# Router logits in the bodies of attention, the reciprocals' product on GpSimd, the last two masks on VectorE

## The chip, the cores and the metric

One core of a Trainium2 chip runs the whole program. Its engines are TensorE (matrix products, transposes), VectorE, ScalarE, GpSimd and SyncE, each with a queue of its own that runs in order; they wait for one another by semaphores, and DMA queues move data between HBM, the on-chip SBUF and back. TensorE writes PSUM only. The metric is the device time of one launch in microseconds, the median of several runs. In the profile the engines are PE, DVE, ACT, POOL and SP, and PEclk is the clock granted to TensorE: 1.00 is 2.4 GHz, 0.50 is 1.2 GHz.

## The reference

Attention that keeps the 32 largest scores of each row, then a mixture of eight experts, of which each token takes two:

```python
scores = scale * np.matmul(q, k.transpose(0, 1, 3, 2))      # 4 batches, 8 heads, 576 tokens, 64 features
kth = np.partition(scores, -32, axis=-1)[..., -32:-31]
attn = np.exp(np.where(scores >= kth, scores, -1e9) - max)   # then / (sum + 1e-9)
x = (attn @ v).transpose(0, 2, 1, 3).reshape(2304, 512)

logits = x @ w_gate                                          # 512 x 8
noisy = logits + np.log1p(np.exp(x @ w_noise)) * noise
top2 = the two largest of noisy per token, weights by softmax
out[token] += weight * (relu(x[token] @ w1[e]) @ w2[e])      # for both experts e; 512 -> 1024 -> 512
```

## The kernel before

**Attention.** Two heads form a pair; there are 16 pairs, four to a batch. A pair is worked in 9 tiles of 128 query rows by 576 keys (tile 4 spans both heads), and two pairs, 18 tiles, make a body. `bodies` writes body 0 and body 7 out and loops over the six between. Each engine runs its own version of the body, in this order for a tile s:

- TensorE transposes the masked probabilities of tile s (L627, L628), makes the scores of tile s+5 (L607, two 288-key halves, each as high and low part), and multiplies the transposed probabilities with v (L642, output 64 features and the row sum).
- ScalarE copies the transposed probabilities (L401, L402), the scores of tile s+5 (L368) and the output of tile s (`o_raw`, L408), makes the exponentials of tile s+2 (L374, L376), and rounds q and k of the next pair (L382, L385).
- VectorE works two tiles at a time, `c` from 0 to 8: eight MAX8 and six MATCH_REPLACE8 find the 32nd largest score (L448, L457, L463). After `c == 2` (for the pair before) and `c == 6` (for the first pair of the body) it runs `normalise`: add 1e-9 to the row sums (L474), reciprocal (L476), product with the nine output tiles into `o_fin` (L481).
- GpSimd makes the mask (L346) and multiplies it with the exponentials (L350), and makes the low parts of q and k (L327, L331).
- SyncE loads q, k and v two pairs ahead and stores `o_fin` to `x_dram` by four DMAs a pair, once `norm_done` says so (L287, L288). These waits stand in one queue.

**Router.** After body 7 SyncE waits for all stores and loads x as two DMAs into `xt` (L296). TensorE goes through 18 tiles of 128 tokens: four transposes into `ps_x` (L657), four matmuls with the router's weights `wr` into `ps_h` (L661, 16 columns: gate and noise); ScalarE copies between the two (`xrT`, L425). Then ScalarE takes Exp and Ln of the noise logits (L430, L432; each has its table load), and VectorE starts the routing at L502: top two, slots, tables. It ends with a table of 43 tiles of tokens.

**Experts.** 43 tiles are gathered, multiplied with the weights of their expert and scattered. The weights of expert 0 are loaded long before.

The names that the change and the steps below touch: `normalise`, `bodies`, `body` of each engine, `ps_x`, `ps_h`, `xt`, `o_rec`, `norm_done`, `x_out`, `x_in`. `ps_h` is not used in attention, nor is `ps_x`.

Of the kernel before, what the change touches and what calls it, by code (L numbers as in the profile page):

```python
# [12 lines left out]
P = 128  # L13
# [4 lines left out]
ALU = mybir.AluOpType  # L18
# [8 lines left out]
def sparse_attention_moe_kernel(  # L27
# [20 lines left out]
    MID = QT // 2  # L48
# [13 lines left out]
    MAXT = 2 * T + E - 1  # L62
    assert KREST == 64 and S % 2 == 0 and QT * P == 2 * S and 2 * HD == P
# [3 lines left out]
    with ExitStack() as ctx, ExitStack() as phase:  # L67
# [45 lines left out]
        o_rec = sb("o_rec", [P, QT, 2])  # L113
        o_fin = sb("o_fin", [P, 2, QT, HD])
        xt = sb("xt", [P, T, D])
        xrT = sb("xrT", [P, 2, DC, P])
        wr = sb("wr", [P, DC, 2 * E])
# [8 lines left out]
        soft = sb("soft", [P, T, E])  # L126
        noisy = sb("noisy", [P, T, E])
# [57 lines left out]
        logits_done = sem("logits_done")  # L185
        soft_step = sem("soft_step")
# [32 lines left out]
        def bodies(eng, body):  # L219

            body(0, True, False)
            with eng.Fori(1, ITERS - 1) as i:
                body(i, False, False)
            body(ITERS - 1, False, True)


        @block.sync
        def _(sp):
# [39 lines left out]
            def body(i, first, last):  # L268
                for u in range(2):
# [11 lines left out]
                    row = (i // 2) * S  # L281
                    col = (i % 2) * (2 * P) + u * P
                    for h in range(2):
                        cols = bass.ds(col + h * HD, HD)
                        full = x_dram[bass.ds(row + h * HD, MID * P), cols].rearrange("(c p) d -> p c d", p=P)
                        half = x_dram[bass.ds(row + (1 - h) * MID * P, HD), cols]
                        sp.dma_start(full, o_fin[:, u, h * (MID + 1):h * (MID + 1) + MID, :]).then_inc(x_out[u], 16)  # L287
                        sp.dma_start(half, o_fin[h * HD:(h + 1) * HD, u, MID, :]).then_inc(x_out[u], 16)  # L288
# [4 lines left out]
            for u in range(2):  # L293
                sp.wait_ge(x_out[u], 64 * ITERS + 1)
            for c in range(2):
                sp.dma_start(xt[:, c * T // 2:(c + 1) * T // 2, :],  # L296
                             x_dram[c * N // 2:(c + 1) * N // 2, :].rearrange("(t p) d -> p t d", p=P)).then_inc(x_in, 16)
# [3 lines left out]
        def _(pool):  # L301
# [34 lines left out]

            def body(i, first, last):
                for s in range(BODY):
                    g = BODY * i + s

# [10 lines left out]
                                            ALU.mult).then_inc(probs_ready, 1)  # L351
                    u, j = s // QT, s % QT
# [9 lines left out]

        @block.scalar
        def _(act):
            def copy_scores(g, s):
# [29 lines left out]
            def body(i, first, last):  # L395
                for s in range(BODY):
# [9 lines left out]

                    act.wait_ge(o_done, g + 1)
                    nc.scalar.activation(o_raw[:, u, j, :], ps_o[:, 0:HD + 1], ACT.Copy).then_inc(o_copied, 1)  # L408
                    if not (last and s + EXP_AHEAD >= BODY):
                        exponentials(g + EXP_AHEAD, s + EXP_AHEAD)  # L410
                    if not (last and u == 1):
# [7 lines left out]
            for t in range(T):  # L419

                act.wait_ge(xr_turned, t + 1)
                if t >= 2:

                    act.wait_ge(logits_done, t - 1)
                nc.scalar.activation(xrT[:, t % 2, :, :], ps_x[:, :].rearrange("p (c n) -> p c n", c=DC),  # L425
                                     ACT.Copy).then_inc(xr_copied, 1)

            act.wait_ge(logits_done, T)
            logits = ps_h[:, 0, 0:T * 2 * E].rearrange("p (t e) -> p t e", t=T)
            nc.scalar.activation(soft[:, :, :], logits[:, :, E:2 * E], ACT.Exp).then_inc(soft_step, 1)  # L430
            act.wait_ge(soft_step, 1)
# [7 lines left out]
        def _(dve):  # L439
            def body(i, first, last):  # L440
                for c in range(QT):
# [10 lines left out]
                    for n in range(ROUNDS - 1):  # L452
# [7 lines left out]
                        for g, r, a in lanes:  # L460
# [3 lines left out]
                                .then_inc(kth_ready if n == ROUNDS - 2 else chain[a], 1)  # L464
                    if c == 2 and not first:
# [4 lines left out]
            def normalise(i, u, first=False):  # L470
# [3 lines left out]
                nc.vector.tensor_scalar(o_rec[:, :, 0], o_raw[:, u, :, HD], 1e-9, None, ALU.add).then_inc(norm_step, 1)  # L474
                dve.wait_ge(norm_step, 2 * pair + 1)
                nc.vector.reciprocal(o_rec[:, :, 1], o_rec[:, :, 0]).then_inc(norm_step, 1)  # L476
                dve.wait_ge(norm_step, 2 * pair + 2)
                if not first:

                    dve.wait_ge(x_out[u], 64 * i + 1)  # L480
                nc.vector.tensor_tensor(o_fin[:, u, :, :], o_raw[:, u, :, 0:HD],  # L481
                                        o_rec[:, :, 1:2].to_broadcast([P, QT, HD]), ALU.mult).then_inc(norm_done, 1)
# [4 lines left out]
            normalise(ITERS - 1, 1)  # L487
# [9 lines left out]
            logits = ps_h[:, 0, 0:T * 2 * E].rearrange("p (t e) -> p t e", t=T)  # L497
            dve.wait_ge(router_in, 48)
            dve.wait_ge(consts_ready, 6)

            dve.wait_ge(soft_step, 2)
            link(nc.vector.tensor_tensor(noisy[:, :, :], soft[:, :, :], noise_sb[:, :, :], ALU.mult))  # L502
            link(nc.vector.tensor_tensor(noisy[:, :, :], noisy[:, :, :], logits[:, :, 0:E], ALU.add))
# [89 lines left out]
        def _(pe):  # L593
# [17 lines left out]

            pe.wait_ge(consts_ready, 6)
# [357 lines left out]
```

## Time and profile before

| | us |
|---|---|
| median of three runs (lowest, highest) | 1462.77 (1459.37, 1463.74) |
| the profiled execution | 1466.79 |
| its span | 1464.9 |
| attention, to the end of the last product | 761.2 |
| stores, load of x, router logits, to the first step of the routing | 827.1 |
| routing, to the first rounding of expert weights | 875.1 |
| experts, to the end of the span | 1464.9 |

Over the span TensorE is busy 1246.9 us (85%), VectorE 934.7 (64%), ScalarE 576.8 (39%), GpSimd 739.6 (50%). These shares average stages with different limits, so the stretches are to be read one by one: in attention VectorE is busy without a break, between attention and routing TensorE works alone, and in the experts TensorE again. A row of the timeline has the start, the duration, the engine, the line, the operation with its output and input, and in brackets how long the engine was idle before it and what ended that.

### The profile page before, as it was taken

To read this page: it belongs to the slowest core of one execution; us is meant where nothing else is said; L and a number is where in the kernel's file an instruction comes from. 1 tells how busy PE (TensorE), PEld (TensorE's weight loads), DVE (VectorE), ACT (ScalarE), POOL (GpSimd) and SP (SyncE) were. 2 spreads that over 40 slices of the span, in tenths; PEclk is the share of its full clock that TensorE was granted. 3 is DMA by queue.
4 is the path that set the end of the run, shared out by engine and by line. 5 is a ranking of instruction groups with operands and counts; after the bars stand their busy time and mean duration, and the time that the engine had idled before them with its cause. 6 is when DMAs were issued, how large, how long until landed. Compare 5 with 4: busy or idle time off the path is not lost. (4 is left out here: it accounts for less than half of the span.)

```text
span 1464.9 us, 20853 instructions
## 1 busy us (share of the span) xinstructions
PE 1246.9 (85%) x5832; PEld 1069.7 (73%) x5833; DVE 934.7 (64%) x1798; ACT 576.8 (39%) x1184; POOL 739.6 (50%) x587
## 2 busy tenths in 40 slices
PE   4988887798888888998856546999999989899997
PEld 3877776687777777877746545878787878778886
DVE  6999999999999999999940345142424233242221
ACT  3555455554545545455421214142324324232221
POOL 4777777867677776777630003242424234342222
PEclk9956657655656555556655558999999999999999
DMA  7311111111111111110012005442414141412110
GB/s 245 122 44 33 46 28 44 45 32 41 32 40 48 32 37 36 40 49 17 9 31 106 1 6 190 135 150 77 165 61 162 56 167 51 167 48 64 61 62 5
DMA packets 80351, 101.95 MB, mean 70 GB/s; under 512 B 47871, under 2 KB 47871, under 8 KB 80322
## 3 DMA queue, kind: packets, MB, share of 16 engines
q1 hardware_dynamic: 70002, 71.43, 15.7%
q0 software_dynamic: 10320, 30.16, 6.4%
q8 instruction: 15, 0.25, 0.1%
q14 instruction: 14, 0.11, 0.0%
HBM read 84.52 MB, written 20.71 MB: 72 GB/s over the span
## 5 line engine op out<-in xcount | busy, mean ns | idle before, releaser
L642 PE MATMUL ps_o<-vA,pT 128*128 128x65 f32 (+3 forms) x1600 | 341.1, 378 | 20.4 <-ACT pT L402 19.6
L642 PEld LDWEIGHTS ps_o<-vA,pT 128*128 128x128 f32 (+3 forms) x1600 | 300.4, 277 | 74.7 <-ACT pT L402 52.6
L346 POOL TENSOR_SCALAR probs<-scores,top 128x576 f32<-128x576 f32 x144 | 247.8, 1721 | 199.2 <-DVE top L463 166.6
L463 DVE MAX8 top<-work 128x8 f32<-128x576 f32 x432 | 304.8, 747 | 0.0
L627 PE MATMUL ps_p<-ident,probs 128*128 128x128 f32 x576 | 143.9, 397 | 85.2 <-POOL probs L350 84.8
L457 DVE MATCH_REPLACE8 work<-top,work 128x576 f32<-128x576 f32 x288 | 211.8, 743 | 0.0
L350 POOL TENSOR_TENSOR probs<-probs,expd 128x576 f32<-128x576 f32 x144 | 202.3, 1405 | 12.0
L627 PEld LDWEIGHTS ps_p<-ident,probs 128*128 128x128 f32 x576 | 92.0, 197 | 105.8 <-issue 72.0
L899 PE MATMUL ps_h<-w1h,xh 128*128 x344 | 141.0, 410 | 27.0 <-DVE xl L843 27.0
L607 PE MATMUL ps_s<-kH,qS 128*128 128x288 f32 x320 | 151.1, 475 | 12.7 <-POOL kL L331 9.4
L748 POOL DMA_INDIRECT out<-y_sb,out_rows x43 | 43.7, 1015 | 231.6 <-DVE y_sb L868 222.8
L843 DVE TENSOR_TENSOR xl<-ps_x,xh 128x512 fp32r<-128x512 f32 x43 | 29.7, 690 | 198.7 <-ACT xh L793 198.7
L868 DVE SCALAR_TENSOR_TENSOR y_sb<-ps_o,slot_weight,prev 128x512 f32<-128x512 f32 x43 | 32.2, 750 | 170.2 <-PE ps_o L925 159.8
L925 PE MATMUL ps_o<-w2h,hh 128*128 x344 | 139.4, 405 | 1.2 <-DVE hl L856 1.2
L899 PE MATMUL ps_h<-w1l,xh 128*128 x344 | 137.8, 401 | 0.0
L899 PE MATMUL ps_h<-w1h,xl 128*128 x344 | 137.6, 400 | 0.0
L925 PE MATMUL ps_o<-w2l,hh 128*128 x344 | 136.0, 395 | 0.0
L925 PE MATMUL ps_o<-w2h,hl 128*128 x344 | 135.4, 393 | 0.0
L607 PE MATMUL ps_s<-kL,qS 128*128 128x288 f32 x320 | 132.3, 416 | 0.0
L408 ACT ACTIVATE o_raw<-ps_o 128x65 f32<-128x65 f32 x144 | 32.5, 225 | 251.3 <-PE ps_o L642 251.3
L810 ACT ACTIVATE hh<-ps_s 128x512 fp32r<-128x512 f32 x86 | 46.7, 596 | 202.5 <-PE ps_s L910 202.5
L799 ACT ACTIVATE hidden<-ps_h 128x512 f32<-128x512 f32 x86 | 50.5, 595 | 187.3 <-PE ps_h L899 187.3
(130 smaller groups left out, 2101.3 us busy)
## 6 DMA issues: line engine op xcount, KB each, us to landing
raw<-w SPq DMA_DIRECT2D x16, 2048.0 KB
q_raw<-q_t SPq DMA_DIRECT2D x64, 144.0 KB, 2.8
k_raw<-k_t SPq DMA_DIRECT2D x64, 144.0 KB, 2.8
out<-zeros SPq DMA_DIRECT2D x18, 256.0 KB
xt<-x_dram SPq DMA_DIRECT2D x2, 2304.0 KB, 11.8
vA<-v SPq DMA_DIRECT2D x32, 128.0 KB, 2.2
x_dram<-o_fin SPq DMA_DIRECT2D x32, 128.0 KB, 1.9
xin<-x_dram,tile_rows POOLq DMA_INDIRECT x43, 3.4
```

What stands on the lines that cost most here:

```text
L346: nc.gpsimd.tensor_scalar(probs[:, s % PRING, :], scores[:, s % RING, :], top[:, s % RING, ROUNDS - 1, 7:8], None, ALU.is_ge).then_inc(mas ...
L350: nc.gpsimd.tensor_tensor(probs[:, s % PRING, :], probs[:, s % PRING, :], expd[:, s % PRING, :], ALU.mult).then_inc(probs_ready, 1)
L457: nc.vector.match_replace(work[:, a, :], top[:, r, n, :], scores[:, r, :] if n == 0 else work[:, a, :], LOWEST).then_inc(chain[a], 1)
L463: nc.vector.max(top[:, r, n + 1, :], work[:, a, :])\
L607: mm = nc.tensor.matmul(ps_s[:, b, 0:HALF], qS[u][h][:, s0:s0 + P], k[:, keys], start=(n == 0), stop=(n == len(parts) - 1))
L627: nc.tensor.transpose(ps_p[:, 0, c * P:(c + 1) * P], probs[:, s % PRING, c * P:(c + 1) * P], ident[:, :])
L642: mm = nc.tensor.matmul(ps_o[a:z, 0:HD + 1], pT[0:rows, s % 2, c * P + a:c * P + z], vA[u][0:rows, h, c, :], start=(c == 0), stop=(c == KB))
L748: nc.gpsimd.indirect_dma_start(out=out, out_offset=bass.IndirectOffsetOnAxis(ap=out_rows[:, u:u + 1], axis=0), in_=y_sb[:, u, :], in_offse ...
L799: nc.scalar.activation(hidden[:, b * 512:(b + 1) * 512], ps_h[:, b, :], ACT.Relu).then_inc(relu_ready, 1)
L810: nc.scalar.activation(hh[:, b * FH:(b + 1) * FH, :], ps_t[:, b, :].rearrange("p (c n) -> p c n", c=FH), ACT.Copy).then_inc(hh_ready, 1)
L899: mm = nc.tensor.matmul(ps_h[:, b, :], x[:, c, :], w, start=(c == 0 and k == 0), stop=(c == DC - 1 and k == 2))
L925: mm = nc.tensor.matmul(ps_y[:, :], x[:, f, :], w, start=(f == 0 and k == 0), stop=(f == FC - 1 and k == 2))
```

## The change

Six edits:

1. `bodies` writes out all eight bodies; no loop is left in attention.
2. VectorE's `normalise` becomes `reciprocals`: add and reciprocal only. The product runs on GpSimd, after tile 7 (for the pair before) and after tile 16, in body 7 after tile 14. Only the last pair's product stays on VectorE. `o_rec` has two halves now.
3. x is loaded batch by batch. In bodies 2, 4 and 6, behind the stores of the first pair, SyncE loads the tiles of x that are complete: 4, 5 and 4 tiles of 128 tokens (`ROUTED` = 0, 4, 9, 13, 18). In bodies 3, 5 and 7 TensorE transposes one such tile behind the attention tiles 1, 4, 7, 10 (and 13 in body 5), and makes its logits behind the next attention tile.
4. The five tiles left (`LATE`) are loaded in two parts: 384 features in body 7, behind the stores of pair 14, and the 128 features of pair 15 at the end. Their logits are summed from two PSUM areas on VectorE into `logit_sb`.
5. The last stores are divided: SyncE issues one head's two DMAs, ScalarE the other's. The Exp of the first 13 tiles' logits is taken within body 7.
6. In body 7 the mask and its product for tiles 16 and 17 are one VectorE operation each, behind its last MAX8, and ScalarE makes the exponentials of both ahead of its wait for an output.

The core of the diff:

```diff
+    ROUTED = [0] + [S * (b + 1) // P for b in range(PAIRS // PAIRS_B - 1)] + [T]
+    EARLY = ROUTED[-2]
+    LATE = T - EARLY
+    DONE = D - P
+    turn_at = {(2 * b + 3, 1 + 3 * k): t for b in range(len(ROUTED) - 2) for k, t in enumerate(range(ROUTED[b], ROUTED[b + 1]))}
+    logits_at = {(i, s + 1): t for (i, s), t in turn_at.items()}
...
-            body(0, True, False)
-            with eng.Fori(1, ITERS - 1) as i:
-                body(i, False, False)
-            body(ITERS - 1, False, True)
+            for i in range(ITERS):
+                body(i, i == 0, i == ITERS - 1)
...
+                    for h in range(1 if last and u else 2):
+                        store_x(sp, pair, h)
+                    if u == 0 and i >= 2 and i % 2 == 0:
+                        b = i // 2 - 1
+                        for w in range(2):
+                            sp.wait_ge(x_out[w], 64 * i + 1)
+                        load_x(sp, ROUTED[b], ROUTED[b + 1], 0, D)
+                    if u == 0 and last:
+                        sp.wait_ge(x_out[0], 64 * ITERS + 1)
+                        sp.wait_ge(x_out[1], 64 * (ITERS - 1) + 1)
+                        load_x(sp, EARLY, T, 0, DONE)
...
+            sp.wait_ge(x_out[1], 64 * ITERS + 1)
+            load_x(sp, EARLY, T, DONE, D)
...
+            def normalise(i, u, first=False):
+                pool.wait_ge(norm_step, 2 * (2 * i + u) + 2)
+                if not first:
+                    pool.wait_ge(x_out[u], 64 * i + 1)
+                nc.gpsimd.tensor_tensor(o_fin[:, u, :, :], o_raw[:, u, :, 0:HD],
+                                        o_rec[:, u, :, 1:2].to_broadcast([P, QT, HD]), ALU.mult).then_inc(norm_done, 1)
...
+                    if last and s >= BODY - 2:
+                        continue
...
+                    if s == 7 and not first:
+                        normalise(i - 1, 1)
+                    if s == (14 if last else 16):
+                        normalise(i, 0, first)
...
+                    if (i, s) in turn_at:
+                        t = turn_at[i, s]
+                        act.wait_ge(xr_turned, t + 1)
+                        if t >= 2:
+                            act.wait_ge(logits_done, t - 1)
+                        nc.scalar.activation(xrT[:, t % 2, :, :], ps_x[:, :].rearrange("p (c n) -> p c n", c=DC),
+                                             ACT.Copy).then_inc(xr_copied, 1)
...
+            act.wait_ge(norm_done, PAIRS)
+            store_x(act, PAIRS - 1, 1)
+            for k in range(LATE):
+                act.wait_ge(late_turned, k + 1)
+                nc.scalar.activation(xlT[:, k, 0:DC - 1, :], late_x[k % 3][:, 0:DONE].rearrange("p (c n) -> p c n", n=P),
+                                     ACT.Copy).then_inc(late_copied, 1)
...
+                    if last and c == QT - 1:
+                        for g, r, a in lanes:
...
+                            nc.vector.scalar_tensor_tensor(out=probs[:, s % PRING, :], in0=scores[:, r, :],
+                                                           scalar=top[:, r, ROUNDS - 1, 7:8], in1=expd[:, s % PRING, :],
+                                                           op0=ALU.is_ge, op1=ALU.mult).then_inc(last_ready, 1)
                     if c == 2 and not first:
-                        normalise(i - 1, 1)
+                        reciprocals(i - 1, 1)
                     if c == 6:
-                        normalise(i, 0, first)
+                        reciprocals(i, 0)
```

Where the rows of the engines move. First TensorE in body 3, which was a turn of the loop: before, the tiles of attention follow one another.

```order
L642 MATMUL ps_o<-vA,pT 128x65 x5
L622 REGISTER_ALU
L625 REGISTER_ALU
L627 MATMUL ps_p<-ident,probs 128x128 x4
L628 MATMUL ps_p<-ident,probs 64x128
L601 REGISTER_ALU
```

The same place after (tiles 1 to 3 of body 3; `xt` is x in SBUF, `xrT` its transposed copy, `wr` the router's weights):

```order
L752 MATMUL ps_o<-vA,pT 128x65 x5
L706 MATMUL ps_x<-ident,xt 128x128 x4
L737 MATMUL ps_p<-ident,probs 128x128 x4
L738 MATMUL ps_p<-ident,probs 64x128
L694 MATMUL ps_s<-kH,qS 128x288
L694 MATMUL ps_s<-kL,qS 128x288
L694 MATMUL ps_s<-kH,qS 128x288
L694 MATMUL ps_s<-kL,qS 128x288
L752 MATMUL ps_o<-vA,pT 128x65 x5
L715 MATMUL ps_h<-wr,xrT 128x16 x4
L737 MATMUL ps_p<-ident,probs 128x128 x4
```

Four transposes of x stand behind one tile's output and four router matmuls behind the next; both lie ahead of the next tile's transposes and of scores that VectorE will want.

GpSimd at the end of body 0, before (mask, product with the exponentials, low part of k):

```order
L331 TENSOR_TENSOR kL<-k_raw,kH 128x576
L346 TENSOR_SCALAR probs<-scores,top 128x576
L350 TENSOR_TENSOR probs<-probs,expd 128x576
L346 TENSOR_SCALAR probs<-scores,top 128x576
L350 TENSOR_TENSOR probs<-probs,expd 128x576
```

And after:

```order
L362 TENSOR_TENSOR kL<-k_raw,kH 128x576
L387 TENSOR_SCALAR probs<-scores,top 128x576
L391 TENSOR_TENSOR probs<-probs,expd 128x576
L374 TENSOR_TENSOR o_fin<-o_raw,o_rec 128x576
L387 TENSOR_SCALAR probs<-scores,top 128x576
L391 TENSOR_TENSOR probs<-probs,expd 128x576
```

The product for `o_fin` stands between the probabilities of tile 16 and the mask of tile 17.

ScalarE behind the last tile of attention, after (before, 18 copies `xrT` followed directly, then the two `soft`):

```order
L248 DMA x_dram<-o_fin 128x4x64
L249 DMA x_dram<-o_fin 64x64
L491 ACTIVATE xlT<-ps_x 128x384
L491 ACTIVATE xlT<-ps_s 128x384 x2
L491 ACTIVATE xlT<-ps_x 128x384
L491 ACTIVATE xlT<-ps_s 128x384
L495 ACTIVATE xlT<-ps_p 128x4x128
```

Two stores are issued ahead of all copies of transposed x.

## Rows read from the trace of the kernel before

**Rows 1.** Busy us of PE, PEld, DVE, ACT, POOL by stretch; then PEclk, DMA share.
```profile
288.00:380.00 92.00, 79.77 (x366) 70.01 (x366) 90.34 (x187) 47.86 (x116) 67.13 (x45) 0.59 0.14 38
...
472.00:563.60 91.60, 80.46 (x370) 70.76 (x369) 89.94 (x187) 47.82 (x116) 66.75 (x45) 0.57 0.14 39
...
655.60:746.00 90.40, 74.78 (x358) 65.28 (x358) 88.94 (x185) 44.26 (x108) 61.31 (x40) 0.61 0.07 17
620.00:640.00 20.00, 19.65 (x80) 17.33 (x80) 19.54 (x40) 10.89 (x27) 14.62 (x11) 0.50 0.13 30
...
780.00:822.00 42.00, 41.31 (x203) 40.91 (x202) 0.00 (x0) 10.35 (x18) 0.00 (x0) 0.50 0.00 1
```

**Rows 2.** Timeline of ScalarE at the end of attention (start us, duration us, what).
```profile
759.70 0.23 ACT L408 ACTIVATE o_raw<-ps_o 128x65 f32<-128x65 f32 x1 [2.67 <-PE ps_o L642]
...
785.00 0.60 ACT L425 ACTIVATE xrT<-ps_x 128x512 f32<-128x512 f32 x1 [1.86 <-PE ps_x L657]
787.45 0.60 ACT L425 ACTIVATE xrT<-ps_x 128x512 f32<-128x512 f32 x1 [1.86 <-PE ps_x L657]
...
825.33 1.28 ACT L432 ACT_TABLE_LOAD   x1
826.63 0.32 ACT L432 ACTIVATE soft<-soft 128x144 f32<-128x144 f32 x1
```

**Rows 3.** Timeline of VectorE, first step of the routing.
```profile
827.08 0.31 DVE L502 TENSOR_TENSOR noisy<-soft,noise_sb 128x144 f32<-128x144 f32 x1 [65.90 <-ACT soft L432]
```

**Rows 4.** Timeline of VectorE in body 3, the step of the reciprocals.
```profile
358.51 0.39 DVE L474 TENSOR_SCALAR o_rec<-o_raw 128x9 f32<-128x9 f32 x1
358.94 0.22 DVE L476 RECIPROCAL o_rec<-o_rec 128x9 f32<-128x9 f32 x1
359.29 0.76 DVE L481 TENSOR_TENSOR o_fin<-o_raw,o_rec 128x576 f32<-128x576 f32 x1
359.97 1.41 DVE L448 MAX8 top<-scores 128x8 f32<-128x576 f32 x2
```

**Rows 5.** GpSimd's group of products (count, busy us, mean ns).
```profile
L350 POOL TENSOR_TENSOR probs<-probs,expd 128x576 f32<-128x576 f32 x144 | 202.3, 1405 | 12.0
```

**Rows 6.** Timeline of TensorE in body 3.
```profile
322.68 3.00 PE L642 MATMUL ps_o<-vA,pT 128*64 128x65 f32 x20
...
331.81 1.11 PE L627 MATMUL ps_p<-ident,probs 128*128 128x128 f32 x4 [1.12 <-POOL probs L350]
...
333.98 2.58 PE L642 MATMUL ps_o<-vA,pT 128*128 128x65 f32 x10
336.49 1.12 PE L627 MATMUL ps_p<-ident,probs 128*128 128x128 f32 x4
...
342.68 0.59 PE L607 MATMUL ps_s<-kH,qS 128*128 128x288 f32 x1
...
344.74 1.90 PE L642 MATMUL ps_o<-vA,pT 128*128 128x65 f32 x10
```

**Rows 7.** Timeline, copy of the two-head tile's scores, and VectorE's start on them.
```profile
344.98 0.65 ACT L368 ACTIVATE scores<-ps_s 128x576 f32<-128x576 f32 x1 [1.17 <-PE ps_s L607]
...
348.63 1.40 DVE L448 MAX8 top<-scores 128x8 f32<-128x576 f32 x2
```

**Rows 8.** Timeline, mask of tile 16 and the stores after the last product.
```profile
750.22 1.11 PE L627 MATMUL ps_p<-ident,probs 128*128 128x128 f32 x4 [0.43 <-POOL probs L350]
...
761.21 0.38 SPq L287 DMA_DIRECT2D x_dram<-o_fin  x1
...
762.82 0.52 SPq L288 DMA_DIRECT2D x_dram<-o_fin  x1
764.66 1.04 SPq L296 DMA_DIRECT2D xt<-x_dram  x2
```

**Rows 9.** DMA issues (KB each, median us from issue to landing).
```profile
q_raw<-q_t SPq DMA_DIRECT2D x64, 144.0 KB, 2.8
...
xt<-x_dram SPq DMA_DIRECT2D x2, 2304.0 KB, 11.8
```

More of the change, by code:

```diff
@@ L116, in sparse_attention_moe_kernel @@
         xrT = sb("xrT", [P, 2, DC, P])
+        xlT = sb("xlT", [P, LATE, DC, P])
         wr = sb("wr", [P, DC, 2 * E])
@@ L126, in sparse_attention_moe_kernel @@
         soft = sb("soft", [P, T, E])
+        logit_sb = sb("logit_sb", [P, T, 2 * E])
         noisy = sb("noisy", [P, T, E])
@@ L360, in _ @@
             bodies(pool, body)
+        late_x = [ps_x, ps_s[:, 0, :], ps_s[:, 1, :]]
         @block.scalar
         def _(act):
+            logits = ps_h[:, 0, 0:T * 2 * E].rearrange("p (t e) -> p t e", t=T)
             def copy_scores(g, s):
@@ L486, in _ @@
             bodies(dve, body)
-            normalise(ITERS - 1, 1)
+            reciprocals(ITERS - 1, 1, True)
             steps = [0]
@@ L609, in make_scores, with turn_x, make_logits @@
                 mm.then_inc(scores_done, 1)
+            def turn_x(t, b):
+                pe.wait_ge(x_in, 16 * (b + 1))
+                if t:
+                    pe.wait_ge(xr_copied, t)
+                for c in range(DC):
+                    mm = nc.tensor.transpose(ps_x[:, c * P:(c + 1) * P], xt[:, t, c * P:(c + 1) * P], ident[:, :])
+                mm.then_inc(xr_turned, 1)
+            def make_logits(t):
+                if t == 0:
+                    pe.wait_ge(router_in, 48)
+                pe.wait_ge(xr_copied, t + 1)
+                for c in range(DC):
+                    mm = nc.tensor.matmul(ps_h[:, 0, t * 2 * E:(t + 1) * 2 * E], xrT[:, t % 2, c, :], wr[:, c, :],
+                                          start=(c == 0), stop=(c == DC - 1))
+                mm.then_inc(logits_done, 1)
             pe.wait_ge(consts_ready, 6)
@@ L620, in body @@
                     u, j = s // QT, s % QT
-                    pe.wait_ge(probs_ready, g + 1)
+                    if last and s >= BODY - 2:
+                        pe.wait_ge(last_ready, s - BODY + 3)
+                    else:
+                        pe.wait_ge(probs_ready, g + 1)
                     if not (first and s == 0):
@@ new lines, in _ @@
+            pe.wait_ge(x_in, 16 * (len(ROUTED) - 1))
+            for k in range(LATE + 1):
+                if k < LATE:
+                    if k >= 3:
+                        pe.wait_ge(late_copied, k - 2)
+                    for c in range(DC - 1):
+                        mm = nc.tensor.transpose(late_x[k % 3][:, c * P:(c + 1) * P], xt[:, EARLY + k, c * P:(c + 1) * P], ident[:, :])
+                    mm.then_inc(late_turned, 1)
+                if k:
+                    pe.wait_ge(late_copied, k)
+                    for c in range(DC - 1):
+                        mm = late_logits(k - 1, c, c == 0, c == DC - 2)
+                    mm.then_inc(logits_done, 1)
@@ L665, in _ @@
+            pe.wait_ge(x_in, 16 * len(ROUTED))
+            for k in range(LATE):
+                b, at = k // 4, (k % 4) * P
+                mm = nc.tensor.transpose(ps_p[:, b, at:at + P], xt[:, EARLY + k, DONE:D], ident[:, :])
+            mm.then_inc(last_turned, 1)
+            pe.wait_ge(last_copied, 2)
+            for k in range(LATE):
+                mm = late_logits(k, DC - 1, True, True)
+            mm.then_inc(rest_done, 1)
             pe.wait_ge(member_ready, 1)
```

110 lines of the change are left out of this document (63 added, 47 removed).

## The prediction

> **What bounds the kernel now.** I read the stretches first: busy time of each engine and the granted clock, one row for each two-pair body of attention and for what follows [rows 1]. In a body VectorE is busy 90.34 of 92 us, and its instructions stand back to back; it sets the pace of attention. TensorE is second: busy 79.77 us of 92 in the body from 288 us, 80.46 of 91.6 in the one from 472, so 12.2 and 11.1 us idle, at a granted clock of 0.59 and 0.57, which means mostly its lower level, 1.2 GHz. After attention nothing overlaps. The last head output is copied at 759.70, the last product ends at 761.2, four stores, a load of all of x and 18 router tiles follow, and VectorE takes up the routing at 827.08 [rows 2, 3]: 67.15 us from the end of that copy, 759.93. The routing (to 875) and the experts (to the end) are not touched, and I keep their time.
>
> **Part 1, the product of the reciprocals off VectorE.** The step costs VectorE 359.97 - 358.51 = 1.46 us: add, reciprocal, product [rows 4]. Without the product, the next MAX8 starts where the reciprocal ends, less the 0.08 us by which such starts overlap here: 359.08, so 0.57 us. That saves 0.89 us, fifteen times: 13.3. I take **13.0 us** of VectorE, since in bodies 0 and 7 the gap ahead of the product is a little shorter. The sixteenth product stays. GpSimd pays 15 products of 128x576; it never ran this one, and its nearest row is 1.405 us, VectorE's own 0.76 [rows 4, 5]. I take 1.4. GpSimd is busy 67.1 of 92 us [rows 1]; less 8 splits of q and k at 1.4 that is 3.1 a tile. For two tiles it has the 9.9 us that VectorE takes for them (91.9 us a body less two steps of 1.46, over nine), and needs 6.2, with a split 7.6, with the product too 9.0: it fits. Queued behind the product at tile 16 is the mask of tile 17, 1.4 us later; TensorE then still has 4.68 us of tile 16 to do, which hides it. If the product cost 2.8 us it would just not fit at tile 7, and about 1 us might be lost in a body. SyncE's stores now wait for GpSimd, and the loads of q and k queue behind them; they are wanted some three tiles later, about 14 us by 4.68 a tile, against 2.1 us of stores and 2.8 us of landing. With the batch load ahead of them (1.3 MB, about 4 us by the rate of the old load, below) it is 9: hidden.
>
> **Part 2, 13 router tiles inside attention.** A router tile took TensorE 787.45 - 785.00 = 2.45 us at 1.2 GHz, by ScalarE's copies behind it [rows 2]. Bodies 3, 5 and 7 get 4, 5 and 4 of them: 9.8, 12.3 and 9.8 us. What TensorE has free at 1.2 GHz: a tile of attention takes 336.49 - 331.81, with a wait ahead of the first only, so 4.68 us [rows 6]. The tile that spans both heads has 4 more score matmuls at 2.06 / 8 = 0.26 us and 3.00 instead of 2.58 us of output, 1.4 more. A body is 18 x 4.68 + 2 x 1.4 = 87.0 us. VectorE's body falls from 91.9, the length of those stretches, to 90.1. So at 1.2 GHz throughout TensorE would need 96.8, 99.3 and 96.8 us for 90.1: it becomes the bound in three bodies, short by 6.7, 9.2 and 6.7. Two things cover that. Scores lie ready before VectorE wants them: those of the two-head tile were copied at 345.63 and wanted at 348.63, 3.0 us, which is the smallest of the bodies [rows 7]. And TensorE is not at 1.2 GHz throughout: 0.57 means 14% of the time at 2.4 GHz. With its stretches of full clock it needs 80.46 us of real time, and 80.46 + 12.3 = 92.8 against 90.1, or 79.77 + 9.8 = 89.6: about even, but bunched in the first two thirds of a body. Bounds: nothing lost if the clock stays as it was; at 1.2 GHz throughout, 6.7 + 9.2 + 6.7 = 22.6, less a margin of 3 to 4 and up to 3.1 each that bodies 4 and 6 win back, 13 to 15 us. A row speaks for the cold side: from 620 to 640 TensorE was busy 19.65 of 20 us and stayed at 0.50, and from 780 to 822, on just these router tiles, 41.31 of 42 at 0.50. I take **6 us** of VectorE waiting, 2 in each of bodies 3 and 7 and the rest in and after 5.
>
> The Trainium skill's page TensorE: Matmul & The Clock Gate (Part 1, What's actually happening) says that a throttled clock is the default and that sustained activity releases it. By that rule more work would buy full clock and the loss would be nil. The two rows of 0.50 under a full load do not bear it out for this mix, so it is a rival and not the forecast.
>
> **Part 3, the end of attention.** The last two masks as one VectorE operation each: nearest rows 0.76 (VectorE's product over the same 576 elements) and 3.1 (GpSimd's two steps, above). TensorE came to tile 16 at 749.8 and waited 0.43 us for its mask [rows 8]; a mask of 0.76 is done before that, one of 3.1 as late as now. I take the first, 0.4 us. TensorE may arrive late at the last tiles from body 7's router work: 1 to 3 us more, I take 1.5. So the last copy of attention comes earlier by 13.0 - 6 + 0.4 - 1.5 = **6 us**, between 13.4 earlier and 5 later (15 us of waits, 3 at the last tiles).
>
> **Part 4, after the last copy (call it 0).** Add, reciprocal, product: 1.25. The stores are halved between two queues, 0.96 instead of 2.13 us of issue (761.21 to 763.34), then 1.32 to the last landing (764.66) [rows 8]: 3.5. The load of the last 128 features of 5 tiles is 320 KB; landing took 2.8 us for 144 KB and 11.8 for 2304 [rows 9]; I take 3.7 with issue: data at 7.2. Beside that TensorE does 384 features of 5 tiles, loaded earlier: transposes and logits are 3/4 of 2.45, 9.2 us. But ScalarE copies nothing before it has issued its stores at 2.2, so the first logits start at 2.9, two transposes being done: 2.9 + 9.2 - 2 x 0.68 = 10.7. That is later than the data. Then 5 transposes at a fourth of 0.9 and their landing (1.3), two copies of 0.60 and 0.25, 5 matmuls at a fourth of 1.55 (2.0), to 15.0; the sum on VectorE 0.3, Exp as Ln 0.32, table load 1.28, Ln 0.32, 0.2 of semaphores [rows 2]: **17.4 us** instead of 67.15, so 49.8 saved. If the small load were as slow as 11.8, data at 15.3 and 22 us in all; if ScalarE's stores held nothing up, 16. VectorE's copy of the early logits and the early Exp lie ahead of this and cost nothing.
>
> **Sum.** 1466.79 (the profiled execution; span 1464.9) - 49.8 - 6 = 1411.0. The median of the three runs, 1462.77, is 4.0 below the profiled one; on it 1407.
>
> **The rivals**, on the median.
> 1. The clock keeps or adds full-clock stretches, TensorE loses nothing: 13.4 instead of 6, **1399.6**. For it: in the sum of real time above the 4-tile bodies fit. Against: the cold rows under full load.
> 2. TensorE stays at 1.2 GHz in the loaded bodies and becomes the bound: VectorE's 13 us are eaten, attention ends 0 to 5 us later, **1413 to 1418**. For it: body 5 ran at 0.57 with 11.1 us idle, and is to take 12.3 [rows 1]. Against: every body had at least some full clock.
> 3. Slower than before: the bodies are now written out eight times instead of looped, and each engine must be fed 108 tiles of straight-line code more. It decides from 55.8 / 108 = 0.52 us a tile, which would give **over 1467**. Against: body 7, straight-line already, keeps VectorE busy 88.94 of 90.4 us, as do the looped ones [rows 1]. The skill's page Runtime: NRT & Kernel Launch (Instruction fetch mechanics) has straight-line code fetched ahead and mostly hidden; no wait in this trace shows otherwise.
> 4. The early load doesn't do its work: x of a batch lands late and TensorE, in order, holds tiles of attention behind it. Each of three batches has some 15 us from the product at tile 16 to its first transpose and needs 9; if it needed 20, 5 us each: near 1422.
>
> **How the numbers follow.** Forecast (a part of the 13 us lost to TensorE, 1402 to 1412) 0.47; rival 1, 0.23; rival 2, 0.22; rival 4, 0.05; rival 3, 0.03. Predicted 1407. The range takes in rivals 1 and 2 and the bounds of part 4, with the spread of the three runs (4 us) about them, 4 us to the good side and 3 to the bad: 1396 to 1421. Faster by over 0.3% (about what a measurement of this kernel can tell from no change) 0.96, within it 0.01, slower 0.03.
>
> **What would show it.** Right: VectorE's groups lose 15 products; its MAX8 on scores waits a few us in all for score copies, in bodies 3, 5, 7 only; 17 us from the last copy of attention to the first routing step; the granted clock in bodies 3, 5, 7 at or below 0.6. Wrong: no such waits and the last pair of MAX8 13 us earlier (rival 1); waits of 10 us and more at 0.50 (rival 2); idle of VectorE with no releaser, evenly over the tiles (rival 3); TensorE's transposes of x waiting for their load (rival 4); experts that last other than 590 us.

## The result and the profile after

The changed kernel takes 1398.28 us (median of 4 runs, 1394.15 to 1399.62) against 1463.26 us before (4 runs): ratio 0.9555, 95% interval 0.9537 to 0.9573. In a later comparison on one chip it was 1400.68 against 1464.57, ratio 0.9575 (0.9551 to 0.9599). So it is 64 to 65 us faster; forecast were 56, with 1396 to 1421 as the range. It came out at the price of the first rival, 1399.6; that it came so close is partly chance, as the experts show below.

The stages, from the profiled executions (the end of attention is the end of the last output copy; the routing starts with the first step on `noisy`):

| us | before | before, second profile | after | after, second profile |
|---|---|---|---|---|
| start of VectorE's last pair of tiles | 737.46 | 737.62 | 724.45 | 724.63 |
| from there to the end of attention | 22.47 | 22.47 | 23.42 | 21.97 |
| from there to the routing | 67.15 | 67.41 | 18.01 | 18.00 |
| routing | 48.04 | 48.05 | 48.04 | 48.04 |
| experts | 589.8 | 589.2 | 584.0 | 583.3 |
| span | 1464.9 | 1464.7 | 1397.9 | 1395.9 |

Three things moved: VectorE's part of attention by 13.0 us, the stage between attention and routing by 49.1, and the experts, which nobody touched, by 6.

**Attention.** VectorE's timeline after, the step of the reciprocals in body 3, against [rows 4]:

```profile
353.63 0.40 DVE L555 TENSOR_SCALAR o_rec<-o_raw 128x9 f32<-128x9 f32 x1
354.06 0.21 DVE L557 RECIPROCAL o_rec<-o_rec 128x9 f32<-128x9 f32 x1
354.19 1.41 DVE L518 MAX8 top<-scores 128x8 f32<-128x576 f32 x2
```

The next MAX8 starts 0.56 us behind the add; it was 1.46. VectorE's last pair of tiles starts here, before and after (the second fence also has the first step of the routing, which answers to [rows 3]):

```profile
737.46 1.41 DVE L448 MAX8 top<-scores 128x8 f32<-128x576 f32 x2
```

```profile
724.45 1.41 DVE L518 MAX8 top<-scores 128x8 f32<-128x576 f32 x2
...
765.88 0.31 DVE L589 TENSOR_TENSOR noisy<-soft,noise_sb 128x144 f32<-128x144 f32 x1 [2.04 <-ACT soft L502]
```

737.46 - 724.45 = 13.01 us. Behind the first tiles the profile names no wait of VectorE for a score copy; its largest loss in attention is 0.35 us in body 3, between two of its own instructions. GpSimd's group of the new products (it answers to [rows 5]) shows 1.16 us each, less than the 1.4 taken:

```profile
L374 POOL TENSOR_TENSOR o_fin<-o_raw,o_rec 128x576 f32<-128x576 f32 x15 | 17.4, 1157 | 0.0
```

Bodies 3, 5 and 7 after, by stretch, with the columns of [rows 1]:

```profile
283.50:374.00 90.50, 80.37 (x417) 71.14 (x417) 88.77 (x186) 49.91 (x120) 69.48 (x47) 0.67 0.20 51
...
464.00:554.20 90.20, 83.60 (x435) 74.23 (x435) 88.82 (x186) 51.09 (x122) 69.53 (x47) 0.66 0.21 55
...
644.30:734.40 90.10, 79.54 (x406) 70.42 (x405) 88.72 (x186) 46.33 (x113) 64.66 (x43) 0.65 0.16 39
```

TensorE ran 417 and 435 matmul records here where it had 366 and 370, and yet its busy time is 80.37 and 83.60 us against 79.77 and 80.46. The column to look at is PEclk: 0.67, 0.66 and 0.65 where before it was 0.59, 0.57 and 0.61. The margin of the scores did shrink. Its smallest value is in body 5, for the two-head tile: ScalarE's copy ended at 522.52, and VectorE started on that pair of tiles 1.40 us later, where [rows 7] had 3.0. (In the second profile after, the smallest value of bodies 1 to 7 is 2.5.)

```profile
521.87 0.65 ACT L417 ACTIVATE scores<-ps_s 128x576 f32<-128x576 f32 x1 [1.16 <-PE ps_s L694]
...
523.92 1.41 DVE L518 MAX8 top<-scores 128x8 f32<-128x576 f32 x2
```

**The end.** ScalarE and then TensorE behind the last output copy; the rows of ScalarE answer to [rows 2], the two stores among them to those of [rows 8]:

```profile
747.64 0.23 ACT L461 ACTIVATE o_raw<-ps_o 128x65 f32<-128x65 f32 x1 [2.67 <-PE ps_o L752]
749.14 0.47 ACTq L248 DMA_DIRECT2D x_dram<-o_fin  x1
749.64 0.54 ACTq L249 DMA_DIRECT2D x_dram<-o_fin  x1
750.52 0.49 ACT L491 ACTIVATE xlT<-ps_x 128x384 f32<-128x384 f32 x1 [2.65 <-issue]
```

```profile
751.06 1.46 PE L766 MATMUL ps_h<-wr,xlT 128*128 128x16 f32 x6 [1.99 <-ACT xlT L491]
...
759.08 1.31 PE L787 MATMUL ps_p<-ident,xt 128*128 128x128 f32 x5
761.25 2.32 PE L766 MATMUL ps_h<-wr,xlT 128*128 128x16 f32 x10 [0.86 <-ACT xlT L497]
```

ScalarE issues its two stores (749.14 to 750.18) and only then copies; TensorE, with two tiles transposed, waits 1.99 us for that first copy. The last five transposes (759.08) follow the matmuls without a wait for their data: the load of 320 KB, in the DMA view of this stretch, landed 3.1 us after its issue at 752.28, 3.7 us before it was wanted.

```profile
xt<-x_dram SPq DMA_DIRECT2D x1, 320.0 KB, 3.1
```

### The profile page after: what moved, and what is told of

It is laid out like the page before. It is cut to its first block and busy times, and to the rows that moved or that the text cites. A ratio compares the mean times of both kernels' runs of the same rounds, so it can differ in the third digit from the quotient of the medians.

```text
span 1397.9 us, 19886 instructions
## 1 busy us (share of the span) xinstructions
PE 1218.6 (87%) x5832; PEld 1043.7 (75%) x5833; DVE 926.4 (66%) x1787; ACT 575.5 (41%) x1187; POOL 751.4 (54%) x598
## 5 line engine op out<-in xcount | busy, mean ns | idle before, releaser
L752 PE MATMUL ps_o<-vA,pT 128*128 128x65 f32 (+3 forms) x1600 | 327.6, 366 | 27.6 <-ACT pT L451 27.3
L752 PEld LDWEIGHTS ps_o<-vA,pT 128*128 128x128 f32 (+3 forms) x1600 | 288.6, 267 | 79.8 <-ACT pT L451 61.9
L387 POOL TENSOR_SCALAR probs<-scores,top 128x576 f32<-128x576 f32 x142 | 244.6, 1722 | 166.9 <-DVE top L533 114.3
L391 POOL TENSOR_TENSOR probs<-probs,expd 128x576 f32<-128x576 f32 x142 | 199.7, 1407 | 11.9
L737 PE MATMUL ps_p<-ident,probs 128*128 128x128 f32 x576 | 140.2, 388 | 61.9 <-POOL probs L391 61.4
L1028 PE MATMUL ps_h<-w1h,xh 128*128 x344 | 142.2, 413 | 24.8 <-DVE xl L972 24.8
L694 PE MATMUL ps_s<-kH,qS 128*128 128x288 f32 x320 | 148.3, 467 | 12.8 <-POOL kL L362 9.4
L694 PE MATMUL ps_s<-kL,qS 128*128 128x288 f32 x320 | 129.5, 408 | 0.0
```

Source lines behind the costliest of these rows:

```text
L387: nc.gpsimd.tensor_scalar(probs[:, s % PRING, :], scores[:, s % RING, :], top[:, s % RING, ROUNDS - 1, 7:8], None, ALU.is_ge).then_inc(mas ...
L391: nc.gpsimd.tensor_tensor(probs[:, s % PRING, :], probs[:, s % PRING, :], expd[:, s % PRING, :], ALU.mult).then_inc(probs_ready, 1)
L694: mm = nc.tensor.matmul(ps_s[:, b, 0:HALF], qS[u][h][:, s0:s0 + P], k[:, keys], start=(n == 0), stop=(n == len(parts) - 1))
L737: nc.tensor.transpose(ps_p[:, 0, c * P:(c + 1) * P], probs[:, s % PRING, c * P:(c + 1) * P], ident[:, :])
L752: mm = nc.tensor.matmul(ps_o[a:z, 0:HD + 1], pT[0:rows, s % 2, c * P + a:c * P + z], vA[u][0:rows, h, c, :], start=(c == 0), stop=(c == KB))
L1028: mm = nc.tensor.matmul(ps_h[:, b, :], x[:, c, :], w, start=(c == 0 and k == 0), stop=(c == DC - 1 and k == 2))
```

## Experiments

Two theories stood against each other. Mine, on record: VectorE's 13 us are partly lost, since TensorE at 1.2 GHz has no room for the router tiles. The rival: VectorE alone sets the pace of attention before and after, and TensorE's room is larger than its time at 1.2 GHz says. All comparisons with before are medians of runs on the same chip.

**Straight-line bodies alone**, in the kernel before:

```diff
-            body(0, True, False)
-            with eng.Fori(1, ITERS - 1) as i:
-                body(i, False, False)
-            body(ITERS - 1, False, True)
+            for i in range(ITERS):
+                body(i, i == 0, i == ITERS - 1)
```

> The kernel before with one edit: all eight bodies written out, no loop. Theory A (straight-line code neither costs nor gives): VectorE's two-tile period stays 9.89 us, its step of the reciprocals falls from 1.46 to about 1.35 us as in bodies 0 and 7, so 1 to 1.5 us less in attention, 1461 to 1463. Rival B (code has to be fetched, and waits for it): VectorE idle with no releaser, several us a body, 1470 or more. Rival C (the loop's branches cost, and writing it out is part of the 65 us gained): 5 us or more off, below 1458.

Measured: 1457.66 us (9 runs) against 1461.85 (12 runs), ratio 0.9973 (0.9956 to 0.9989). VectorE's last pair starts at 736.30, 1.16 us sooner, and its timeline in body 3 shows where:

```profile
358.20 0.39 DVE L472 TENSOR_SCALAR o_rec<-o_raw 128x9 f32<-128x9 f32 x1
358.62 0.21 DVE L474 RECIPROCAL o_rec<-o_rec 128x9 f32<-128x9 f32 x1
358.87 0.76 DVE L479 TENSOR_TENSOR o_fin<-o_raw,o_rec 128x576 f32<-128x576 f32 x1
359.54 1.41 DVE L446 MAX8 top<-scores 128x8 f32<-128x576 f32 x2
```

The step is 1.34 us here and was 1.46; the gap between reciprocal and product is 0.04 instead of 0.13. The two-tile period is 9.89 us in both. The profile is that of theory A, and rival B is out: no new waits. The median, though, is 4.2 us lower and so outside theory A's 1461 to 1463, and below the 1458 of rival C. Up to the routing the profile explains 1.3 us of it; the rest of the difference between the profiles lies in the experts, 584.7 us against 589.8, which no edit touched and which vary from run to run (below).

**The product alone on GpSimd**, in the kernel before, loop kept:

```diff
+                    if s == 7 and not first:
+                        normalise(i - 1, 1)
+                    if s == (14 if last else 16):
+                        normalise(i, 0, first)
...
-                        normalise(i - 1, 1)
+                        reciprocals(i - 1, 1)
-                        normalise(i, 0, first)
+                        reciprocals(i, 0)
```

> The kernel before with one edit: 15 of the 16 products of the reciprocals on GpSimd, loop kept, router at the end. Theory A (VectorE alone sets the pace of attention): 15 x 0.87 = 13.0 us off, about 1450, last MAX8 pair 13 us earlier, GpSimd's product near 1.4 us. Rival B (part of it turns into waits for scores or probabilities, since TensorE at 1.2 GHz needs 87 of 90 us): less than 10 us off, MAX8 on scores waits. Rival C: GpSimd's product is much longer than 1.4 us and delays masks.

Measured: 1450.28 us against 1461.85, ratio 0.9924 (0.9896 to 0.9952), 11.6 us. The last pair starts at 725.32, 12.1 us sooner, with no wait for scores, and GpSimd's product took 1.16 us. So A, the product being worth 12.1 and the rest of the 13.0 coming from the code without the loop.

**The product back on VectorE**, in the changed kernel (the reverse edit):

```diff
-                    if s == 7 and not first:
-                        normalise(i - 1, 1)
-                    if s == (14 if last else 16):
-                        normalise(i, 0, first)
...
-                        reciprocals(i, 0)
+                        reciprocals(i, 0, first)
...
-                if end:
-                    dve.wait_ge(norm_step, 2 * pair + 2)
+                dve.wait_ge(norm_step, 2 * pair + 2)
+                if not first:
                     dve.wait_ge(x_out[u], 64 * i + 1)
```

> The changed kernel with the product of the reciprocals back on VectorE, all else kept. Theory A (in the changed kernel too VectorE sets the pace and TensorE's router work is covered): 13 us slower than the changed kernel, about 1411. Rival B (TensorE with its router work is near the bound, so VectorE's gain is worth less there): 5 to 9 us slower, 1404 to 1407.

Measured: 1408.60 us, ratio to before 0.9640 (0.9605 to 0.9674). The median lies between the numbers of the two theories; the stages decide. The last pair starts at 736.47. This is the cleanest row of the study: straight-line code without router work had it at 736.30, and with the 13 router tiles in attention it is 736.47. The 0.17 us between them are there from the start: the first pair of tiles began at 13.73 in the one profile and at 13.98 in the other. **The router tiles cost VectorE nothing that can be measured.** From 736.47 to 724.45 the product is worth 12.0 us, with router work beside it as much as without.

**The masks of tiles 16 and 17 back on GpSimd**, in the changed kernel:

```diff
-                    if last and s >= BODY - 2:
-                        continue
...
-                    if last and c == QT - 1:
-                        for g, r, a in lanes:
...
-                            nc.vector.scalar_tensor_tensor(out=probs[:, s % PRING, :], in0=scores[:, r, :],
...
-                    if last and s >= BODY - 2:
-                        pe.wait_ge(last_ready, s - BODY + 3)
-                    else:
-                        pe.wait_ge(probs_ready, g + 1)
+                    pe.wait_ge(probs_ready, g + 1)
```

> The changed kernel with the masks and products of tiles 16 and 17 back on GpSimd. Theory A (TensorE is still busy with tile 15 when either mask is ready): within 1 us of the changed kernel, 1398 to 1400; TensorE's wait ahead of tile 16 up to 0.5 us. Rival B (the masks stand on the path at the end): 2 to 4 us slower, with as much wait ahead of tiles 16 and 17.

Measured: 1397.55 us (1394.01 to 1400.29), no difference; from the last pair to the end of attention 23.40 us, as in the first profile after, with the masks on VectorE (23.42). Its rows ahead of tiles 16 and 17 have no wait:

```profile
738.38 1.12 PE L721 MATMUL ps_p<-ident,probs 128*128 128x128 f32 x4
...
743.07 1.12 PE L721 MATMUL ps_p<-ident,probs 128*128 128x128 f32 x4
```

**Only the router's part**, both the product and the masks put back:

```diff
-                        reciprocals(i, 0)
+                        reciprocals(i, 0, first)
...
-                    if last and s >= BODY - 2:
-                        continue
```

> The changed kernel with the product of the reciprocals back on VectorE and the last two masks back on GpSimd: only the router's work inside attention, the divided loads and stores and the straight-line code are left. Theory A (router work in attention costs VectorE nothing, masks matter only when VectorE is the late one): as with the product alone put back, 1406 to 1411, last pair of MAX8 at 736.5, the wait ahead of tile 16 present, up to 0.5 us longer at the end. Rival B (the masks are worth more here): 2 us slower than with the product alone put back.

Measured: 1409.71 us, ratio 0.9626 (0.9599 to 0.9652). Here TensorE is on time at the end, and the wait ahead of tile 16 is back; the second fence is the same place with the masks on VectorE (the product back alone):

```profile
749.03 1.11 PE L717 MATMUL ps_p<-ident,probs 128*128 128x128 f32 x4 [0.43 <-POOL probs L389]
```

```profile
748.73 1.12 PE L733 MATMUL ps_p<-ident,probs 128*128 128x128 f32 x4
```

The first comes 0.30 us later though its VectorE was 0.20 us ahead: 22.47 and 21.97 us from the last pair, so the masks give 0.50 us where TensorE is on time. The other profiles say the same: with the masks on GpSimd 22.47 or 22.48 us in all but one, with them on VectorE 21.97 or 21.96 in all but two. The three exceptions are 23.37 to 23.42, on either side: there TensorE is late, and the masks give nothing.

**The router tiles of bodies 3, 5 and 7 worked twice**, in the changed kernel:

```diff
+                for again in range(2):
-                for c in range(DC):
-                    mm = nc.tensor.transpose(ps_x[:, c * P:(c + 1) * P], xt[:, t, c * P:(c + 1) * P], ident[:, :])
+                    for c in range(DC):
+                        mm = nc.tensor.transpose(ps_x[:, c * P:(c + 1) * P], xt[:, t, c * P:(c + 1) * P], ident[:, :])
```

and the same around the four matmuls of `make_logits`.

> The changed kernel with every router tile of bodies 3, 5 and 7 transposed twice and its logits made twice (same results): 2.45 us more TensorE work at 1.2 GHz for each of 13 tiles, 9.8, 12.3 and 9.8 us a body. Theory A (the first dose was covered by the scores' margin of 3 to 5 us and by stretches at 2.4 GHz, and little cover is left): VectorE waits for scores in bodies 3, 5 and 7, 8 to 20 us in all, and the kernel is as much slower. Rival B (TensorE's clock rises with the load, as the page TensorE: Matmul & The Clock Gate of the Trainium skill has it): granted clock 0.75 or more in these bodies, VectorE waits under 4 us.

Measured: 1403.95 us (4 runs, 1402.07 to 1415.24). VectorE's last pair starts at 729.18, so the second dose of 31.9 us of TensorE work at 1.2 GHz costs VectorE 4.7 us, less than the 8 that A had as its low end. Now the profile has what I had looked for in vain after the change, VectorE waiting for a score copy (total us, times, longest us), the two waits, and the bodies where they happen:

```profile
DVE top L518 <- ACT scores L417: 2.5, 2, 1.6
```

```profile
525.82 1.42 DVE L518 MAX8 top<-scores 128x8 f32<-128x576 f32 x2 [1.61 <-ACT scores L417]
...
568.12 1.42 DVE L518 MAX8 top<-scores 128x8 f32<-128x576 f32 x2 [0.87 <-ACT scores L417]
```

```profile
463.50:556.70 93.20, 89.69 (x460) 81.10 (x458) 90.09 (x186) 49.23 (x118) 66.96 (x45) 0.62 0.21 53
556.70:648.40 91.70, 79.94 (x404) 70.49 (x404) 89.46 (x186) 49.69 (x121) 72.22 (x48) 0.66 0.15 39
```

Body 5 lasts 93.2 us instead of 90.2, with TensorE busy 89.69 of them, and body 6 91.7. The two named waits are 2.5 us. Of the rest, 0.2 us are there before the first pair of tiles, and 1.8 lie in three other pairs of tiles of bodies 5 and 6 that are longer by 0.2 to 1.0 us than their like, without a wait that the profile names; why is open. PEclk is 0.69, 0.62 and 0.69 in bodies 3, 5 and 7: the second dose did not raise it clearly further, so rival B's 0.75 did not come. Bodies 3 and 7, with twice four tiles (19.6 us at 1.2 GHz), last 90.5 and 90.1 us, as with one dose; body 5, with twice five (24.5 us), does not keep the pace. In this one profile the limit lies between the two.

**All last stores on SyncE**, in the changed kernel:

```diff
-                    for h in range(1 if last and u else 2):
+                    for h in range(2):
...
-            act.wait_ge(norm_done, PAIRS)
-            store_x(act, PAIRS - 1, 1)
```

> The changed kernel with all four stores of the last pair on SyncE, none on ScalarE. Theory A (ScalarE's two stores hold back its first copies, and TensorE waits 1.99 us for them, while the load of the last features has slack): the first routing step comes 1.5 to 2 us sooner after the last output copy, 16.0 to 16.5 instead of 18.0. Rival B (the load becomes late, since four stores are issued in one queue): as long as now or longer, TensorE waits for the load ahead of the last five transposes.

Measured: 1395.32 us (5 runs, 1392.76 to 1397.09), ratio 0.9533 (0.9507 to 0.9558). From the last output copy to the routing 15.96 us instead of 18.01. TensorE and SyncE in that stretch:

```profile
749.06 1.46 PE L763 MATMUL ps_h<-wr,xlT 128*128 128x16 f32 x6
...
757.08 1.31 PE L784 MATMUL ps_p<-ident,xt 128*128 128x128 f32 x5
759.24 2.31 PE L763 MATMUL ps_h<-wr,xlT 128*128 128x16 f32 x10 [0.85 <-ACT xlT L494]
```

```profile
750.78 0.52 SPq L249 DMA_DIRECT2D x_dram<-o_fin  x1
752.59 0.36 SPq L252 DMA_DIRECT2D xt<-x_dram  x1
```

The first matmuls start at 749.06 without a wait, and the last transposes at 757.08, still after the load, although this is issued 0.3 us later than with divided stores (752.59 against 752.28). Dividing the stores saved 0.3 us of a transfer that had slack, and cost 2.05 us of a path that had none.

The two were then run side by side:

> The changed kernel once more, beside the next one on the same chip. Up to the experts the stages agree with the first profile within 0.5 us (first routing step 18.0 us after the last output copy); the experts take 579 to 590 us; median 1396 to 1400.

> The changed kernel with all four last stores on SyncE, beside the changed kernel. If the 2.05 us that the stage was shorter is the whole effect, the median is 1.5 to 3 us below that of the changed kernel; if it is given back in the experts, the medians agree within 1 us.

Measured: 1400.68 us (1397.66 to 1404.44) and 1397.56 us (1392.12 to 1399.63), 5 runs each; the stage 18.00 and 15.95. The first of these lies 0.7 us above what was expected. The medians differ by 3.1 us here, and by 3.0 between the first measurements of the two kernels, which were not taken side by side. The intervals of the two ratios (0.9551 to 0.9599, 0.9513 to 0.9568) overlap, so the total says "probably", and the stage, twice the same to 0.01 us, says 2.05. This is the fastest version measured.

**ScalarE's stores behind its first two copies**, the other way to free TensorE:

```diff
             for k in range(LATE):
+                if k == 2:
+                    act.wait_ge(norm_done, PAIRS)
+                    store_x(act, PAIRS - 1, 1)
```

> The changed kernel with ScalarE's two stores behind its first two copies of transposed x. Theory A: the same 1.5 to 2 us sooner, since TensorE can go on at once, and the stores are issued within 1 us of the product's end. Rival B: ScalarE's wait for the product then holds the third copy, and nothing is gained.

Measured: the stage is 15.96 us, as in theory A. The median, 1400.43 us, hides it: its 6 runs lie between 1393.81 and 1406.81, and the profiled one was the fastest. Why its runs spread so is open.

**The kernel before, once more:**

> The kernel before, profiled once more. If the experts differ by some us from run to run of one program (where a stretch at 1.2 GHz falls on work or on a wait), the stages up to 875.1 us agree within 0.5 us and the experts take 580 to 588 instead of 589.8 us. If the experts always take 589.8 in this kernel, the 5.8 us that they are shorter in the changed one belong to the change.

Measured: stages to 875.55 us as before, within 0.5 us, and the experts 589.2, as in the first profile. So the first half of the expectation held and the second did not: these two profiles agree, and by the expectation's own words the experts' gain would belong to the change. The runs of before whose profiles were not kept speak against that. Both profiled runs of before are long ones, with spans of 1464.9 and 1464.7 us; eleven other runs of the same program on one chip have spans of 1456.3 to 1466.8, the median 1460.1. If their earlier stages took as long as in the two profiles, their experts took 581 to 592 us, the median 585. And other kernels with the same experts' code took between 579.3 and 586.5:

| kernel | before, twice | straight | product alone | after, twice | product back | masks back | twice the router | stores on SyncE, twice | stores later | router only |
|---|---|---|---|---|---|---|---|---|---|---|
| experts, us | 589.8, 589.2 | 584.7 | 584.2 | 584.0, 583.3 | 579.3 | 584.1 | 583.1 | 583.5, 585.4 | 581.3 | 586.5 |

Two things make the difference. One is the clock. Behind the gather at a change of expert, the chain of waits has (start us, us, what), before and in the second profile after, the same 24 matmuls:

```profile
1188.26 0.66 PE ps_x L882 x4
1188.91 7.07 PE ps_o L925 x24
```

```profile
1188.65 5.47 PE ps_o L1054 x24
```

Over the 7.07 us the granted clock is 0.76 on average, so part of them ran at 1.2 GHz; over the 5.47 it is 1.00. The other, and the larger one between the first profiles, is TensorE's idle time. The experts of both, with the columns of [rows 1]:

```profile
875.12:1464.90 589.78, 543.87 (x2580) 448.01 (x2580) 184.44 (x188) 175.09 (x231) 200.36 (x216) 0.97 0.30 101
```

```profile
813.92:1397.90 583.98, 543.23 (x2580) 447.53 (x2580) 185.47 (x188) 175.53 (x231) 200.93 (x216) 0.97 0.31 102
```

TensorE is busy 0.6 us less and idle 5.2 us less (45.9 against 40.8); its named waits for gathered rows are 12.3 against 9.8 us, and those for the low part of x, made on VectorE behind the gather, 27.0 against 24.8. Nothing in the experts was changed, and no run links the shorter waits to an edit. What fixes them, and where the clock falls, stays open.

## Why the prediction was right, and where its parts were not

**Direction and range** were right: 1398.3 lies in 1396 to 1421. It lies at the low end because one term of the sum was wrong and one was missing; the range held because it took in the first rival, and the mechanism that was forecast, VectorE waiting for TensorE, did not occur. For the profiled execution the forecast was 1411.0 and 1399.62 was measured. The 11.4 us are: attention ended 12.06 us sooner instead of 6 (6.1), the stage behind it gave 49.1 instead of 49.8 (-0.7), the experts took 5.8 less, and the time around the span 0.2 less.

**Part 1, 13.0 us of VectorE:** 13.01. The digit is luck in part: the step is shorter by 0.90 us twelve times and by 0.79 three times, which is 13.2; 0.35 are lost in body 3, and small differences elsewhere make up the rest. The runs divide it: 11.9 to 12.1 from the product, 1.2 from the code without the loop. I had counted the latter as if the step cost 1.46 throughout, and so had credited to the product what belonged to the loop. GpSimd's product was 1.16 us, between VectorE's 0.76 and its own 1.405, and it held up no mask that mattered: TensorE's waits for masks, over bodies 1 to 7, were 74.4 us before and 69.4 with the product alone moved.

**Part 2, "I take 6 us of VectorE waiting":** the step that failed. Measured: no wait for a score copy after the change, and no loss between two kernels that differ in the router work (0.17 us, all of it there before the first pair of tiles). The prediction's own sign, a granted clock at or below 0.6 in bodies 3, 5 and 7, did not show either: 0.67, 0.66 and 0.65. I had two rows of full load at 0.50 and let them stand for bodies 3, 5 and 7. One of them, 780 to 822, was router work alone, which is not the mix of a body, and the other was 20 us of one body. What the bodies did instead, by the clock of their stretches in 12 profiles:

| mean PEclk (lowest, highest) | bodies 3, 5, 7 | bodies 2, 4, 6 |
|---|---|---|
| no router work in attention (4 profiles) | 0.61 (0.54, 0.69) | 0.61 (0.56, 0.69) |
| 13 router tiles in bodies 3, 5, 7 (8 profiles) | 0.68 (0.63, 0.73) | 0.62 (0.56, 0.70) |

The clock rose in the bodies that got work and nowhere else, and TensorE's busy time there went from 77.9 to 80.0 us a body, where the sum at 1.2 GHz had 10.6 more. Its idle time in such a body fell from about 14 to 11 us. So the direction of the rule in the Trainium skill's page TensorE: Matmul & The Clock Gate (Part 1, What's actually happening), that sustained activity releases the clock, held for the first dose, against my reading of the rows; it did not carry a second dose in body 5 (0.62, and 4.7 us of delay there and behind it). Whether the rise is due to the router work itself or to TensorE having fewer gaps was not separated. The margin of the scores carried the rest: it fell from 3.0 to 1.4 us and never to nothing. My real-time sum, 80.46 + 12.3 = 92.8 against 90.1, was wrong in adding work at 1.2 GHz to a time that contains both clocks, as if the clock of the whole body would stay; body 5 measured 83.60.

**Part 3:** TensorE late at the last tiles, 1 to 3 us with 1.5 taken: with the masks' gain together 0.95 longer and 0.5 shorter in the two profiles after (23.42 and 21.97 against 22.47), so 1.45 late in the one and on time in the other. The masks, 0.4 us: 0.50 where TensorE is on time, 0 where it is late. The argument, that only the wait ahead of tile 16 can go, was right.

**Part 4, 17.4 us:** 18.01. The order of what ends last was right: ScalarE's stores, TensorE's partial logits, data not waited for. I also saw the stores' cost, and priced their removal at 1.4 us; it is 2.05.

**The rivals.** The first (nothing lost) was the case and had 0.23. The second (TensorE the bound) did not happen; with twice the router work body 5 shows its beginning. The third (straight-line code stalls) is refuted by the edit made alone, 1457.66 against 1461.85. The fourth (x lands late) has no trace: no router transpose inside attention waited for its load.

**Missing:** that the untouched experts differ by up to 10 us between profiles. Some 2 to 3 us of the 64 to 65 are likely theirs: up to the routing's end the profiles of the two kernels differ by 62.0 us (mean of two each). Without them the median would have been near 1401, so the hit on rival 1's 1399.6 is partly theirs as well.

## What to carry to other kernels

Work put on the second-busiest engine need not cost the time that it takes there alone: count how long its consumer's buffers last and what the engine's clock does under the mixed load, from a stretch with that mix, and not from one with the added work by itself. Don't add durations at one clock to a busy time that contains both. When a step is divided between queues, look at what stands behind it in the second queue: here 0.3 us of issue saved held up 2 us of the path. Compare stages rather than totals when an untouched stage varies by more than the effect.

## What the runs showed of the hardware

- TensorE's granted clock over a two-pair body rose from 0.61 to 0.68 of full speed when 10 to 12 us (at 1.2 GHz) of transposes and narrow matmuls were added to a body in which it was already busy for 78 of 92 us, while the same transposes and matmuls by themselves, 41.31 of 42 us busy, ran at 0.50.
- With twice that added work (19.6 us at 1.2 GHz) two such bodies kept the pace at 0.69; with 24.5 us one did not, at 0.62 (one profile).
- A step of three dependent VectorE operations takes 1.46 us in a loop and 1.34 us in straight-line code; the gap ahead of the third is 0.13 against 0.04 us. VectorE's two-tile period, 9.89 us, is the same in both.
- GpSimd multiplied 128x576 with an operand broadcast over 64 elements in 1.16 us, and two full operands of that size in 1.41 us.
- The same experts' code took 579.3 to 589.8 us. Between the first profiles before and after, 5.2 of 5.8 us are idle time of TensorE around gathers. Behind one gather 24 matmuls took 7.07 us at a mean granted clock of 0.76, and 5.47 at 1.00.
